# Attention scores of a head pair by one zero-padded product in place of two half-array products

**Trace summary.** The page is one execution under the profiler, slowest core; times in us unless marked ns, Lnnn a source line. Parts: engine busy times, 40 slices in busy tenths (PEclk is TensorE's granted clock), DMA queues, the critical chain, the costliest instruction groups (busy, mean ns, idle before and its releaser), DMA issues.

```text
span 1011.5 us, 17212 instructions
## 1 busy us (share of the span) xinstructions
PE 995.1 (98%) x6816; PEld 920.9 (91%) x6816; DVE 445.6 (44%) x1152; ACT 351.6 (35%) x1001; POOL 80.3 (8%) x81
## 2 busy tenths in 40 slices
PE   6999999999999999999999999999999999999998
PEld 5888999999999999999999888888888888889997
DVE  6677755556555664554344323223222322322222
ACT  5565544444344444443345511212121211212112
POOL 2002210002000000000056700000000000000000
PEclk9999999999999999999999999999999999999999
DMA  8355531025010210200343400100020002001000
GB/s 228 114 164 112 113 54 53 25 71 102 26 37 26 81 44 26 69 25 6 122 125 115 152 1 1 55 22 1 1 76 1 1 1 75 1 1 38 1 1 36
DMA packets 45199, 55.64 MB, mean 55 GB/s; under 512 B 6376, under 2 KB 33864, under 8 KB 45120
## 3 DMA queue, kind: packets, MB, share of 16 engines
q1 hardware_dynamic: 37536, 51.00, 16.8%
q0 software_dynamic: 7584, 3.56, 2.7%
HBM read 45.08 MB, written 9.44 MB: 54 GB/s over the span
## 4 chain that ended last, share of the span: by engine, by line
PE 93%; DVE 3%; ACT 2%; DMA 1%; issue 1%; SPq 0%; DVEq 0%; ACTq 0%
PE bank L390 29%; PE bank L392 28%; PE bank L391 28%; PE bank L366 2%; PE bank L334 2%; PE bank L350 2%; PE bank L354 1%; PE bank L376 1%; PE bank L341 1%; ACT weights L728 1%; DVE weights L556 0%; ACT prob L686 0%; DMA k_sb<-kT 0%; DVE g_sb L581 0%; DMA landing<-w 0%
## 5 line engine op out<-in xcount | busy, mean ns | idle before, releaser
L390 PE MATMUL bank<-x_hl,weights 128*128 128x464 f32 (+3 forms) x928 | 326.8, 352 | 0.3 <-DVE weights L556 0.3
L391 PE MATMUL bank<-x_hl,weights 128*128 128x464 f32 (+3 forms) x928 | 322.9, 348 | 0.0
L392 PE MATMUL bank<-x_hl,weights 128*128 128x464 f32 (+3 forms) x928 | 322.8, 348 | 0.0
L390 PEld LDWEIGHTS bank<-x_hl,weights 128*128 128x128 f32 x928 | 176.3, 190 | 11.4 <-DVE weights L556 0.9
L391 PEld LDWEIGHTS bank<-x_hl,weights 128*128 128x128 f32 x928 | 176.5, 190 | 10.2
L392 PEld LDWEIGHTS bank<-x_hl,weights 128*128 128x128 f32 x928 | 176.4, 190 | 10.3
L390 PE MATMUL bank<-g_hl,weights 128*128 128x384 f32 (+1 forms) x448 | 148.1, 331 | 0.8 <-DVE g_hl L586 0.8
L391 PE MATMUL bank<-g_hl,weights 128*128 128x384 f32 (+1 forms) x448 | 143.2, 320 | 0.0
L392 PE MATMUL bank<-g_hl,weights 128*128 128x384 f32 (+1 forms) x448 | 143.1, 319 | 0.0
L599 DVE TENSOR_TENSOR u_sb<-bank,u_sb 128x464 f32<-128x464 f32 (+1 forms) x60 | 38.3, 638 | 201.5 <-ACT u_sb L750 201.5
L750 ACT ACTIVATE u_sb<-bank 128x464 f32<-128x464 f32 (+1 forms) x60 | 33.4, 557 | 195.9 <-PE bank L392 195.9
(11 more groups left out here) (93 smaller groups left out, 1037.3 us busy)
## 6 DMA issues: line engine op xcount, KB each, us to landing
landing<-w SPq DMA_DIRECT2D x44, 256.0 KB, 3.4
v_win<-v_windows SPq DMA_DIRECT2D x46, 105.0 KB
q_sb<-qT SPq DMA_DIRECT2D x46, 96.0 KB, 2.0
k_sb<-kT SPq DMA_DIRECT2D x14, 288.0 KB, 3.4
yT_scratch<-y_sb SPq DMA_DIRECT2D x20, 192.0 KB, 2.0
y_raw<-yT_scratch SPq DMA_DIRECT2D x4, 928.0 KB, 5.1
outT<-out_sb SPq DMA_DIRECT2D x16, 232.0 KB, 2.2
v_pool<-v_rows POOLq DMA_DIRECT2D x24, 144.0 KB, 4.6
```

The lines of the kernel that those rows point to most:

```text
L390: nc.tensor.matmul(out, w_hi, x_hi, start=first, stop=False)
L391: nc.tensor.matmul(out, w_hi, x_lo, start=False, stop=False)
L392: return nc.tensor.matmul(out, w_lo, x_hi, start=False, stop=last)
```

**Timings so far.**

| | before |
|---|---|
| time, median of 3 | 1013.29 us (1012.76 to 1013.7) |
| the profiled execution | 1013.57 us, span 1011.5 us |
| granted clock, mean | 0.999 |
| PE busy | 995.1 us (98%), 6816 instructions |
| PEld (weight loads) busy | 920.9 us (91%) |
| DVE busy | 445.6 us (44%) |
| ACT busy | 351.6 us (35%) |
| chain that ended last | PE 93%, DVE 3%, ACT 2%, DMA 1%, issue 1% |

**Task.**

```python
q_d = q.reshape(B, H, Sd, 4, D).mean(axis=3)        # k_d, v_d alike; B=4, H=8, S=576, D=64
out_d = softmax(q_d @ k_d.T / sqrt(D)) @ v_d
out_up = np.repeat(out_d, 4, axis=2)
scores = np.where(abs(i - j) < 4, q @ k.T / sqrt(D), -1e9)
x = out_up + softmax(scores) @ v                    # 2304 tokens x 512
h = x @ w_in                                        # 512 -> 2048
x = elu(h) @ w_out                                  # 2048 -> 512
out = (silu(x @ w_gate) * (x @ w_val)) @ w_out2     # 512 -> 1536 -> 512
```

**Patch.** The queries of a unit are stored as `[P, tile, head, 64]`. The 64 partitions of a head hold its queries in its own block and zeros in the other head's block. So one product over all 128 partitions gives the scores of both heads, on 128 partitions of the output as before. The zeros are written once at the start; each load of queries is now two transfers of 64 partitions. The pooled queries come from a sum over the whole padded tile, with the columns in the order tile, head, query; the copy of the transposed pooled probabilities and the pooled output product read that order. The number of score products in a unit goes from 6 local and 2 pooled to 3 local and 1 pooled.

```diff
-        q_sb = ra("q_sb", [P, 2, GROUP], F32)
+        q_sb = ra("q_sb", [P, 2, TILES, 2, QT], F32)
...
-        q_pool = ra("q_pool", [P, 2, QT], F32)
+        q_pool = ra("q_pool", [P, 2, P], F32)
...
-        q_first = first("q_first", [P, 2, GROUP], F32)
+        q_first = first("q_first", [P, 2, TILES, 2, QT], F32)
...
+            pe.wait_ge(zeros_set, 7)
             for t in range(TILES):
                 k0 = first_key(j * TILES + t)
-                for half in range(2):
-                    rows = slice(DH * half, DH * half + DH)
-                    nc.tensor.matmul(x[rows, t * WIN:(t + 1) * WIN], q[rows, t * QT:(t + 1) * QT],
-                                     k[rows, k0:k0 + WIN], start=True, stop=True)
+                nc.tensor.matmul(x[:, t * WIN:(t + 1) * WIN], q[:, t, :, :].rearrange("d h q -> d (h q)"), k[:, k0:k0 + WIN],
+                                 start=True, stop=True)
             if j == 0:
                 pe.wait_ge(k_pooled, a * PAIRS + p + 1)
             pe.wait_ge(q_pooled, u + 1)
-            for half in range(2):
-                rows = slice(DH * half, DH * half + DH)
-                mm = nc.tensor.matmul(x[rows, LOC:SCORES], q_pool[rows, u % 2, :], k_pool[rows, p, :],
-                                      start=True, stop=True)
+            mm = nc.tensor.matmul(x[:, LOC:SCORES], q_pool[:, u % 2, :], k_pool[:, p, :], start=True, stop=True)
             mm.then_inc(scores_done, 1)
...
-                    at = LOCT + (2 * kc + half) * PQ
-                    mm = nc.tensor.matmul(y[cols, O_AT + GROUP:O_AT + GROUP + PQ], v_pool[:, a % 2, p, kc, cols],
-                                          pT[:, at:at + PQ], start=(kc == 0), stop=(kc == 1))
+                    at = LOCT + 2 * kc * PQ
+                    of_head = pT[:, at:at + 2 * PQ].rearrange("k (t h q) -> k t h q", t=TILES, h=2)[:, :, half, :]
+                    mm = nc.tensor.matmul(y[cols, O_AT + GROUP:O_AT + GROUP + PQ].rearrange("d (t q) -> d t q", t=TILES),
+                                          v_pool[:, a % 2, p, kc, cols], of_head, start=(kc == 0), stop=(kc == 1))
...
-            nc.vector.tensor_reduce(q_pool[:, u % 2, 0:PQ], by_token(q_home(u)), AXX, ALU.add).then_inc(q_pooled, 1)
+            nc.vector.tensor_reduce(q_pool[:, u % 2, 0:2 * PQ], by_token(q_home(u).rearrange("p t h q -> p (t h q)")), AXX,
+                                    ALU.add).then_inc(q_pooled, 1)
...
+            for half in range(2):
+                rows = slice(DH * half, DH * half + DH)
+                nc.vector.memset(q_sb[rows, :, :, 1 - half, :], 0.0).then_inc(zeros_set, 1)
+                nc.vector.memset(q_first[rows, :, :, 1 - half, :], 0.0).then_inc(zeros_set, 1)
...
-            out = pT[:, LOCT:LOCT + POOLT].rearrange("k (c h q) -> k c h q", c=2, h=2)
-            src = bank_y(u)[0:SPH, 0:2 * P].rearrange("k (c h q) -> k c h q", c=2, h=2)[:, :, :, 0:PQ]
+            out = pT[:, LOCT:LOCT + POOLT].rearrange("k (c q) -> k c q", c=2)
+            src = bank_y(u)[0:SPH, 0:2 * P].rearrange("k (c q) -> k c q", c=2)[:, :, 0:2 * PQ]
...
-            sp.dma_start(q_home(u), qT[a, p, :, j * GROUP:(j + 1) * GROUP]).then_inc(done, 16)
+            for half in range(2):
+                rows = slice(DH * half, DH * half + DH)
+                sp.dma_start(q_home(u)[rows, :, half, :], qT[a, p, rows, j * GROUP:(j + 1) * GROUP].rearrange("d (t q) -> d t q", t=TILES)).then_inc(done, 16)
```

More of the change, by code:

```diff
@@ L276, in q_home @@
         def q_home(u):
-            return q_first[:, u - 2, :] if 2 <= u < PROLOGUE else q_sb[:, u % 2, :]
+            return q_first[:, u - 2, :, :, :] if 2 <= u < PROLOGUE else q_sb[:, u % 2, :, :, :]
         def k_home(u):
@@ L286, in wait_qk @@
             if 2 <= u < PROLOGUE:
-                eng.wait_ge(qk_first_loaded[u - 2], 32)
+                eng.wait_ge(qk_first_loaded[u - 2], 48)
             else:
-                eng.wait_ge(qk_loaded[u % 2], 32 * max(1, u // 2))
+                eng.wait_ge(qk_loaded[u % 2], 48 * max(1, u // 2))
         def wait_vwin(eng, u):
@@ L615, in _ @@
             nc.vector.memset(neg_scale[:, TILES:TILES + 1], -SCALE / POOL ** 2).then_inc(zeros_set, 1)
-            dve.wait_ge(zeros_set, 3)
+            dve.wait_ge(zeros_set, 7)
             dve_pool_q(dve, 0)
```

**Estimate beforehand.** TensorE was taken to bound the kernel up to about 480 us, 98% busy. Dearer units (4.3 us) plus start terms (0.8, 0.5, 0.3 us) gave 5 to 6 us slower, less what is hidden: 1018 us, range 1008 to 1022.

**Outcome.** Change in run time: +1.5%.

The changed kernel takes 1028.69 us (median of four runs, 1027.55 to 1033.78) against 1013.12 us; the ratio is 1.0154, with a 95% interval from 1.0131 to 1.0177. It is slower by about 15.6 us.

The account below looks back on a forecast made before the run.

Parts of the forecast that it names:

- The sign: Whole kernel: slower, with chance 0.58, against 0.3 for faster and 0.12 for within 0.2%.
- the load of 128 float32 columns holds the pace: TensorE's scores: six local instructions at 0.11 us plus 0.24 us pooled, 0.90 for 0.76 us; taken as 0.12 us a unit.
- the two instructions of a product might each load only half and cost 64 ns: Rival, TensorE's scores: half-precision loads, 64 not 110 ns, 0.13 us less a unit, 5.5 us back over 44; 1009.5 us, chance 0.3.
- the start costs 1.6 us: Kernel start: 0.8 us for query load issues, 0.5 for VectorE's query sums, about 0.3 for first units at the lower clock.
- the dearer products charged to 36 units: TensorE's scores in some 36 of 48 units, where TensorE ends the wait: 0.12 us each, 4.3 us.
- less what is hidden: Whole sum: 5 to 6 us slower, reduced by an unsized hidden part; the zeroing hides behind the first transfer.
- the lower clock only in the first units: Kernel start: the first units at the lower clock add about 0.3 us.

**Why the prediction was wrong.**

It forecast 5 to 6 us slower (1018 us, 1008 to 1022). The sign held; the kernel became 15.6 us slower, outside the range.

- **The main cause, stated outright.** Two things make up most of it. Full-array score products are slower than the overlapping half-array ones they replace: of the 13.6 us that the profiled execution has lost by its last product, 5.4 come evenly from the products of 38 units. And the delays of the change together lengthen TensorE's waits in the first 100 us, and its clock falls to 1.2 GHz at some of them: 6.8 us arise between the fifth and the tenth unit, where the first long wait for VectorE grew from 0.72 to 1.87 us and products ran at half the pace for 13.3 us (53.0 to 63.0 and 97.1 to 100.5 us). Another 1.3 us arise before that. With the waits of the changed kernel filled by products that nothing reads, the clock did not fall, and 2.6 of the 6.8 us remained; so 4.2 went with the clock. The ratio sank from 1.0154 to 1.0084, about 7 us (4.8 by the medians). From the other side, two waits lengthened by 2.4 us in all in the unchanged kernel cost it about 7 us (ratio 1.0066, 1.0046 to 1.0085).
- **Step: the load of 128 float32 columns holds the pace, so a unit costs 0.12 us more.** Right, and 1 us short in its sum. Six instructions take 0.72 us start to start (0.12 each) where twelve took 0.42 (0.035 each), the two pooled ones 0.21 in place of 0.34; the period of a unit grew from 10.66 to 10.81 us, 0.14 us. Over the 38 units behind the tenth that is 5.4 us, where 4.3 were forecast for 36. With the local products alone put back into halves the period was 10.66 again, and the ratio 1.0063, about 9 us below the changed kernel. That it is the load and not something else in a full-array instruction is argued, not shown: full-array instructions of 70 columns (0.12 us) and of 192 columns (0.11 us) start about equally far apart, so their columns do not set the pace. The Trainium skill, "TensorE: Matmul & The Clock Gate", section "LDWEIGHTS (loading the stationary operand)", gives the load of the stationary operand as its columns divided by 1.2, in ns: 107 ns for 128. The 0.12 us here and the 0.11 us of the products of 192 columns agree with it at the granted clock of 1.00; at 0.50 the same products of 192 columns start 0.21 us apart, which the formula as it stands does not give.
- **Step: the two instructions of a product might each load only half and cost 64 ns, which would make the kernel faster (1009.5 us, chance 0.3).** The trace refutes it: 0.12 us each.
- **Step: the start costs 1.6 us.** Near: the first unit's outputs were 2.1 us late, the fifth's 1.3, since products reached their full pace earlier (at 25.8 us and not 35.4). That is partly luck: with one transfer per query load they reached it only at 43.5 us, and the fifth unit was 5.0 us late. A query issue takes 0.61 us and not 0.42, as two transfers of 64 partitions in pieces of 256 bytes.
- **The step that failed: the dearer products charged to 36 units, a fixed sum for the start, and "less what is hidden".** The forecast took delays outside TensorE's own path as hidden or worth their own length, and so put nothing down for the units between the start and the tenth. Measured, 6.8 us were lost between the fifth and the tenth unit. From 45 to 90 us TensorE waits for VectorE, which waits for weights that SyncE issues behind the queries and keys. There the three issues ahead of the weights took 1.1 us longer in all, a query sum 0.2 us longer, and the products before were slower; a wait of 0.72 us became 1.87 us. The forecast had the lower clock only in the first units; it did not ask whether a longer wait brings it back. This term is the larger part of the 10 us between forecast and result; 1.1 us more come from the 38 later units, and 1.7 us of the profiled execution lie behind its last product.
- **No single part of the change owns that term.** The split query loads alone, in the kernel before, gave a ratio of 1.0073, with all products in halves. Yet with one transfer per load and the full products kept it was still 1.0124. With the local products in halves and the split kept it was 1.0063, with both undone 1.0027. The effects are not additive: each delay moves the waits, and where the clock falls varies between executions of one kernel. The ten runs with both undone go from 1013.45 to 1022.01 us, and the kernel before itself went from 1013.38 to 1017.59 us on the same chip. The mean granted clock does not settle it either: one execution of the changed kernel had 0.998 and took 1028.79 us, another 0.991 and took 1028.6 us. So the size of the term is known from one trace, and its share by part only roughly.

**What to carry to other kernels.**

Before two half-array float32 products are merged into one padded with zeros, compare them instruction by instruction: on 70 columns one with 128 stationary columns took 0.12 us here, no less than one of 192 columns (0.11), and two overlapping halves with their four instructions take 0.14 us against 0.24. Fewer instructions are no gain by themselves. Where TensorE already waits 0.7 to 1.3 us in a stretch bound by other engines, treat any further microsecond of delay as able to cost the clock, and read the starts of equal products against each other, not the busy share: it was 98% in both kernels.

**What was not expected of the hardware.**

- A wait of 1.87 us was enough for the granted clock to be at 0.50 (1.2 GHz) when TensorE went on, and it stayed there for 10 us although TensorE was then busy without a break; in the kernel before with split loads it stayed for 17 us. In the eight profiled executions the clock fell during, or within 0.9 us after, waits of 1.70, 1.82, 1.87, 1.96, 2.24 (twice) and 2.59 us, and did not fall at waits of 1.49, 1.59, 1.84, 1.88, 1.95 and 2.04 us. So the length of the wait alone does not decide it.
- Twice, in the changed kernel and in the one with one transfer per load, the clock fell 2 us after the end of a wait of 1.1 us, with dense products in between. At the same place the four other traces with waits of 1.1 to 1.2 us show no fall.
- Before its first rise the clock is not in the record: the windows of the kernel before read 1.00 from 24 to 34 us, while products of 192 columns start 0.21 us apart. The starts of equal products show it.
- The issue of a query load on SyncE takes 0.33 us for 128 partitions of 768 bytes and 0.61 us for 64 partitions in three pieces of 256 bytes each. There are more pieces (192 against 128) and half the bytes, so the cost does not follow the bytes. The issue of the keys behind it, the same line in every kernel, takes 0.60 us (median) in all four kernels with split query loads and 0.43 us in the four others; why is open.
- The two instructions of the full pooled product (144 columns) take less start to start than the four in halves, 0.21 against 0.34 us, the opposite of the local ones; with the local products in halves, the full pooled ones take 0.26.
